# Features of later blocks turned by VectorE and transfers instead of TensorE

### What is the reference?

```python
def phi(x):                                     # 8 x 8 products = 64 features of a head
    a = np.einsum('rd,bhsd->bhsr', S1, x)
    b = np.einsum('rd,bhsd->bhsr', S2, x)
    return np.einsum('bhsi,bhsj->bhsij', a, b).reshape(*x.shape[:-1], r * r)
q_p, k_p = (phi(q), phi(k))
kv, z = np.einsum('bhsf,bhsd->bhfd', k_p, v), np.sum(k_p, axis=2)
x = np.einsum('bhsf,bhfd->bhsd', q_p, kv) / (np.einsum('bhsf,bhf->bhs', q_p, z)[..., None] + 1e-06)
...
xn = x / np.sqrt(np.mean(x * x, axis=-1, keepdims=True) + 1e-06) * rms_g
g, val = xn @ w_gate, xn @ w_val
x = (g / (1.0 + np.exp(-g)) * val) @ w_out
...
logits = x @ phi       # then softmax over tokens feeds the slots, relu(slots @ w1) @ w2 is
                       # the slots' output, and softmax over slots brings it back to tokens
```

### What does the change do?

For blocks 3 to 8 the eight (block 8: four) transposes on TensorE and the two copies by ScalarE into `qpT` are gone. VectorE transposes 32 x 32 squares of `qp` into `qZ` in two instructions, and 16 transfers on the sync queue put the squares into `qpT`, of which there are now two. Queries, projections and features of these blocks are made two blocks ahead instead of one. The buffer `hTz` shares its memory with the new ones and is cleared later. Two of VectorE's steps move to other chunks: the keys' transposes from 2, 3, 8 to 3, 6, 8, the logits' from 7 to 6.

```diff
...
         qp = area3[:, 0, :].rearrange("p (t f) -> p t f", t=HT)
-        qpT = area3[:, 1, :].rearrange("p (n w) -> p n w", n=HP)
+        NF = 3
+        area5 = sb("area5", [P, 2 * HT * H * FT])
+        qZ = area5[:, 0:HT * H * FT].rearrange("p (f n t u) -> p f n t u", n=HP, t=HT, u=NS)
+        qpT = [x.rearrange("p (n w) -> p n w", n=HP) for x in (area3[:, 1, :], area5[:, HT * H * FT:])]
         den = sb("den", [P, HT * H])
...
-            for b in range(1, B):
-                for j in range(max(2 * b - 5, 0), 2 * b - 3):
-                    tokens_of(j)
+            def features_of(jn):
+                sp.wait_ge(s_nd_ps, jn - 1)
+                sp.wait_ge(s_qZ_ready, jn + 1 - NF)
+                for f in range(P // NS):
+                    for x in range(P // NS):
+                        sp.dma_start(qpT[jn % 2][f * NS:(f + 1) * NS, :, :].rearrange("p n (t x u) -> p (n t) x u", t=HT, u=NS)
+                                     [:, :, x, :],
+                                     qZ[x * NS:(x + 1) * NS, f, :, :, :].rearrange("p n t u -> p (n t) u")).then_inc(s_qZ_stored, 16)
+            def load_queries(b):
                 sp.wait_ge(s_qT_ready, 2 * b)
...
                     by_head(q_in, q[b], h, s_q_loaded)
-            tokens_of(2 * B - 5)
+            load_queries(1)
+            load_queries(2)
+            features_of(NF)
+            tokens_of(0)
+            features_of(4)
+            tokens_of(1)
+            load_queries(3)
+            features_of(5)
+            tokens_of(2)
+            features_of(6)
+            tokens_of(3)
...
             sp.dma_start(w1_sb, w1.rearrange("e d f -> d e f")).then_inc(s_w1_loaded, 16)
+            features_of(7)
+            tokens_of(4)
             sp.wait_ge(s_wg_lo, NG)
...
-            for j in range(2 * B - 4, NY):
+            features_of(NB)
+            for j in range(5, NY):
                 tokens_of(j)
...
                     pool.memset(slotZ[:, :], 0.0)
-                    pool.memset(hTz[:, :, :, :], 0.0).then_inc(done, 1)
                     pool.memset(ones[:, :], 1.0).then_inc(done, 1)
...
-                        pool.wait_ge(done, 9 + n)
+                        pool.wait_ge(done, 8 + n)
                         pool.affine_select(out=rep[:, :], in_=rep[:, :], compare_op=ALU.not_equal, fill=1.0, base=NS * n,
...
             inverse_rms(NB)
+            pool.wait_ge(s_nd_ps, NB + 1)
+            pool.memset(hTz[:, :, :, :], 0.0).then_inc(done, 1)
             for j in (NB - 2, NB - 1, NB):
...
                     step(j, c)
-                    if c == 2 and not last:
+                    if c == 2 and j + 1 < NF:
                         features_T(j + 1)
...
-            def queries_T(jn, half, b):
+            def queries_T(jn):
+                half, b = jn % 2, jn // 2
                 if jn == NB:
...
                 nt = width(jn) // P
-                if later(HP * jn):
+                if later(HP * jn) and jn <= NF:
                     dve.wait_ge(s_qpT_ps, HP * jn)
...
                                   a_ij, over_i(b_sb[:, :, :], nt * H), ALU.mult).then_inc(s_qp_ready, 1)
+            def feature_squares(jn):
+                nt = width(jn) // P
+                dve.wait_ge(s_qp_ready, jn + 1)
+                if later(jn - NF):
+                    dve.wait_ge(s_qZ_stored, FD * (jn - NF))
+                for n in range(HP):
+                    ins = dve.transpose(qZ[:, :, n, 0:nt, :].rearrange("p f t u -> p t f u"),
+                                        qp[:, 0:nt, :].rearrange("p t (n f d) -> p t n f d", n=HP, d=NS)[:, :, n, :, :])
+                ins.then_inc(s_qZ_ready, 1)
...
                         key_products(NG * keys_in(j) + c - 10)
-                    if c in (2, 3, 8) and keys_in(j):
-                        keys_T(NG * keys_in(j) + (2, 3, 8).index(c))
+                    if c in (3, 6, 8) and keys_in(j):
+                        keys_T(NG * keys_in(j) + (3, 6, 8).index(c))
                     if c == 2 and not first and keys_in(j - 1):
                         head_moments(keys_in(j - 1))
-                    if c == 0 and not last:
-                        queries_T(j + 1, odd ^ 1, nb)
+                    if c == 0 and j + 1 < NF:
+                        queries_T(j + 1)
+                    if c == (5 if j + 2 == NF else 0) and NF <= j + 2 <= NB:
+                        queries_T(j + 2)
                     step(j, c)
-                    if c == 1 and not last:
+                    if c == 1 and j + 1 < NF:
                         features(j + 1)
-                    if c == 9 and 0 <= j - 1 < NY:
+                    if c == (8 if j + 2 == NF else 1) and NF <= j + 2 <= NB:
+                        features(j + 2)
+                    if c == (9 if j + 2 == NF else 6 if j + 2 == NF + 1 else 2 if keys_in(j) else 3) and NF <= j + 2 <= NB:
+                        feature_squares(j + 2)
+                    if c == (10 if j + 2 == NF else 9) and 0 <= j - 1 < NY:
                         finished_blocks(j - 1)
...
                         split_x(j + 1, odd ^ 1)
-                    if c == (2 if last else 7) and not first:
+                    if c == (2 if last else 6) and not first:
                         logits(j - 1)
...
                 keys_T(g)
-            queries_T(0, 0, 0)
+            queries_T(0)
             for g in range(NG - 1):
...
                 pe.wait_ge(s_qT_ready, jn + 1)
-                if later(2 * jn):
-                    pe.wait_ge(s_x_ready, 2 * jn)
-                if later(jn - 2):
-                    pe.wait_ge(s_logit_ready, jn - 2)
+                ahead = 1 if jn > NF else 0
+                if later(2 * (jn - ahead)):
+                    pe.wait_ge(s_x_ready, 2 * (jn - ahead))
+                if later(jn - 2 - ahead):
+                    pe.wait_ge(s_logit_ready, jn - 2 - ahead)
                 for t in range(width(jn) // P):
...
-                pe.wait_ge(s_qpT_ready, HP * jn + HP)
+                if jn < NF:
+                    pe.wait_ge(s_qpT_ready, HP * jn + HP)
+                else:
+                    pe.wait_ge(s_qZ_stored, FD * (jn + 1 - NF))
+                if NF <= jn < NB:
+                    pe.wait_ge(s_qp_ready, jn + 2)
                 pe.wait_ge(s_kv_ready, min(b + 1, B))
...
                             moments_of = kv[:, b if whole else 2 * t + x, hp, :]
-                            ins = mm(bk[rows, col], qpT[:, hp, tok], moments_of)
+                            ins = mm(bk[rows, col], qpT[jn % 2][:, hp, tok], moments_of)
                 ins.then_inc(s_nd_ps, 1)
...
                                 moments(keys_in(j - 1))
-                            projections(j + 1)
+                            if j + 1 < NF:
+                                projections(j + 1)
+                            elif j + 2 <= NB:
+                                projections(j + 2)
+                        if c == 8 and j + 2 == NF:
+                            projections(j + 2)
                         if c == 9 and keys_in(j):
...
                     if not last:
-                        if c == 2:
+                        if c == 2 and j + 1 < NF:
                             features_T(j + 1)
...
```

More of the change, by code:

```diff
@@ L180, in fused_attention_moe @@
         comb_e = logit[:, 0:NT, :]
-        hTz = sb("hTz", [P, E, FC, NS])
+        assert E * FC * NS == 2 * HT * H * FT
+        hTz = area5[:, :].rearrange("p (e c s) -> p e c s", e=E, c=FC)
         s_out = sb("s_out", [P, P])
@@ L229, in fused_attention_moe @@
         s_qpT_ps = sem("qpT_ps")
+        s_qZ_ready = sem("qZ_ready")
+        s_qZ_stored = sem("qZ_stored")
         s_qpT_ready = sem("qpT_ready")
@@ L257, in fused_attention_moe @@
         NY = NB - 1
-        YD = 16 * (P // NS) * (P // NS)
+        YD = FD = 16 * (P // NS) * (P // NS)
         s_logit_ready = sem("logit_ready")
@@ L497, in features_T @@
                             act.wait_ge(s_nd_ps, jn)
-                    act.activation(qpT[:, hp, 0:width(jn)], (bank_a, bank_c)[hp][:, 0:width(jn)], ACT.Copy)\
+                    act.activation(qpT[jn % 2][:, hp, 0:width(jn)], (bank_a, bank_c)[hp][:, 0:width(jn)], ACT.Copy)\
                         .then_inc(s_qpT_ready, 1)
```

### Where does the old version spend its time?

The page is one execution under the profiler, slowest core; times in us unless marked ns, Lnnn a source line. Parts: engine busy times, 40 slices in busy tenths (PEclk is TensorE's granted clock), DMA queues, the critical chain, the costliest instruction groups (busy, mean ns, idle before and its releaser), DMA issues.

```text
span 304.3 us, 6596 instructions
## 1 busy us (share of the span) xinstructions
PE 291.7 (96%) x2595; PEld 238.0 (78%) x2595; DVE 223.0 (73%) x428; ACT 165.7 (54%) x314; POOL 29.8 (10%) x50
## 2 busy tenths in 40 slices
PE   7789999999999999999999999999999999999983
PEld 7677788888888887888888878887888778797572
DVE  4746977976887879768877797688678767975414
ACT  2565665645656556446565564465546556557422
POOL 1266001000100010003400100020010000000000
PEclk9999999999999999999999999999999999999997
DMA  7999400000013000100130001999300100010007
GB/s 191 324 223 221 101 2 1 2 0 2 0 17 72 19 0 13 28 0 2 16 87 4 0 15 24 380 373 312 68 10 0 26 11 0 13 24 2 2 4 293
DMA packets 34928, 21.94 MB, mean 72 GB/s; under 512 B 19537, under 2 KB 31570, under 8 KB 34898
## 3 DMA queue, kind: packets, MB, share of 16 engines
q1 hardware_dynamic: 34610, 21.23, 26.0%
q10 hardware_dynamic: 288, 0.30, 0.4%
HBM read 17.45 MB, written 2.23 MB: 65 GB/s over the span
## 4 chain that ended last, share of the span: by engine, by line
PE 85%; DVE 4%; DMA 4%; SPq 2%; ACT 2%; issue 2%; DVEq 0%; ACTq 0%
PE bank L956 81%; DMA area<-in_moe_w_out 4%; PE bank L995 2%; PE bank L1029 1%; DVE hl L813 1%; SPq L341 1%; DVE area L948 1%; DVE hid L807 1%; ACT woh L594 1%; DVE area L725 0%; PE bank L1107 0%; DVE cmax_a L864 0%; DVE area L699 0%; PE bank L1042 0%; SPq L347 0%
## 5 line engine op out<-in xcount | busy, mean ns | idle before, releaser
L807 DVE TENSOR_TENSOR hid<-bank,silu 128x512 f32<-128x512 f32 (+1 forms) x108 | 71.0, 658 | 48.2 <-PE bank L956 25.9
L545 ACT ACTIVATE silu<-bank 128x512 f32<-128x512 f32 (+1 forms) x108 | 62.0, 574 | 67.2 <-PE bank L956 66.3
L813 DVE TENSOR_TENSOR hl<-hid,hh 128x512 fp32r<-128x512 f32 (+1 forms) x108 | 71.1, 658 | 0.0
L553 ACT ACTIVATE hh<-hid 128x512 fp32r<-128x512 f32 (+1 forms) x108 | 65.0, 602 | 4.3 <-DVE hid L807 4.3
L956 PE MATMUL bank<-xh,wgh 128*128 128x512 f32 (+1 forms) x108 | 42.9, 397 | 1.8 <-DVE xl L776 1.3
L956 PE MATMUL bank<-hh,woh 128*128 128x512 f32 (+1 forms) x108 | 43.5, 402 | 0.0
L956 PE MATMUL bank<-xh,wvh 128*128 128x512 f32 (+1 forms) x108 | 41.1, 380 | 0.0
L956 PE MATMUL bank<-xh,wvl 128*128 128x512 f32 (+1 forms) x108 | 41.1, 380 | 0.0
L956 PE MATMUL bank<-hh,wol 128*128 128x512 f32 (+1 forms) x108 | 41.1, 380 | 0.0
L956 PE MATMUL bank<-xh,wgl 128*128 128x512 f32 (+1 forms) x108 | 41.0, 380 | 0.0
L956 PE MATMUL bank<-hl,woh 128*128 128x512 f32 (+1 forms) x108 | 40.9, 378 | 0.0
(11 more groups left out here) (147 smaller groups left out, 345.7 us busy)
## 6 DMA issues: line engine op xcount, KB each, us to landing
area<-in_moe_w SPq DMA_DIRECT2D x1, 4096.0 KB, 13.6
area<-in_moe_w SPq DMA_DIRECT2D x8, 512.0 KB, 7.2
q_in<-in_q SPq DMA_DIRECT2D x16, 128.0 KB, 2.8
y_nat<-in_v SPq DMA_DIRECT2D x4, 512.0 KB, 7.1
out<-area SPq DMA_DIRECT2D x8, 256.0 KB, 2.2
area<-in_k SPq DMA_DIRECT2D x14, 128.0 KB, 5.9
y_nat<-area SPq DMA_DIRECT2D x112, 16.0 KB, 1.8
area<-in_moe_w_gate SPq DMA_DIRECT2D x1, 768.0 KB, 7.0
```

The lines of the kernel that those rows point to most:

```text
L545: act.activation(silu[n][:, 0:w], gate_b[n][:, 0:w], ACT.Silu).then_inc(s_silu_ready, 1)
L553: act.activation(hh[m % NH][:, 0:w], hid[m % 2][:, 0:w], ACT.Copy).then_inc(s_hh_ready, 1)
L807: dve.tensor_tensor(hid[n][:, 0:w], val_b[n][:, 0:w], silu[n][:, 0:w], ALU.mult).then_inc(s_hid_ready, 1)
L813: dve.tensor_tensor(hl[m % NH][:, 0:w], hid[m % 2][:, 0:w], hh[m % NH][:, 0:w].bitcast(F32), ALU.subtract).then_inc(s_hl_ready, 1)
```

### How fast was the old version?

| what | before |
|---|---|
| time, median of 3 runs | 306.15 us (305.89 to 306.91) |
| the profiled execution, its span | 306.57 us, 304.3 us |
| granted TensorE clock, mean | 0.994 |
| TensorE busy | 291.7 us, 96% |
| VectorE busy | 223.0 us, 73% |
| ScalarE busy | 165.7 us, 54% |
| share of the chain that ended last: TensorE | 85% |
| of it line 995 (transposes of the features) | 2% |
| transfers y_nat<-area (112 of 16 KB), issue to landing | 1.8 us |

### What was predicted before the run?

TensorE was taken to set the pace in blocks 0 to 7. 306.15 us before, less 4.8 us of removed transposes, plus 0.3 us of stops, gave 301.65, rounded to 301.7 us; 8 times in 10 between 300.8 and 303.8 us.

### Did it help?

The edit hardly moved the run time (-0.47%).

| | time, median | span of the profiled execution | ratio to before, 95% interval |
|---|---|---|---|
| before | 305.65 us (8 runs) | 304.3 us | |
| changed | 304.62 us (303.21 to 305.18, 8 runs) | 301.8 us | 0.9953 [0.9932, 0.9975] |

By the ratio the change makes the kernel 1.4 us faster (0.0047 x 305.65; 0.8 to 2.1 us by the interval); the two medians alone lie 1.03 us apart. The forecast was 4.4 us. The two profiled executions took 306.57 and 304.61 us, 1.96 us apart.

The account below looks back on a forecast made before the run.

Parts of the forecast that it names:

- TensorE sets the pace from block 0 to block 7: Blocks 0 to 7: TensorE bounds the time, busy 31.00 of 31.00 us in block 4's window, VectorE 24.49 us.
- 4.8 us leave TensorE's program: Features' transposes removed: 0.87 us in each of blocks 3 to 7, 0.44 us in block 8, all on the path.
- VectorE carries 1.4 us more per block and stays under TensorE: Two added VectorE transposes of 0.705 us per block: about 25.9 us of work in about 30 us.
- The sync queue holds the transfers: Features come 11.4 us after the squares; tokens and features together take 19.2 us of issues per block, which fits.
- The rival that forecast a slower kernel through this queue: Six feature batches each 1 us late at attention behind weights or tokens: 307.4 us; slower given chance 0.04.
- I allow 0.3 us for such stops.: TensorE stops, mainly block 2, chunk 6, where key step, two squares, normalising and logits meet: 0.3 us added.

Follow-up runs that it names:

- both edits: Changed kernel with the keys' transposes back at chunks 2, 3, 8 and block 4's squares at chunk 8 instead of 6: 302.23 us, ratio 0.9871.
- the two moves alone: Kernel before with only the keys' transposes moved to chunks 3, 6, 8 and the logits' step to chunk 6: 307.10 us, ratio 1.0022.
- keys back: Changed kernel with the keys' transposes back at chunks 2, 3, 8, squares left in place: 303.55 us, ratio 0.9922.
- squares later: Changed kernel with block 4's squares at chunk 8 of block 2 instead of chunk 6, keys at 3, 6, 8: 303.38 us, ratio 0.9908.

### Why the prediction missed

The forecast was 301.7 us; the changed kernel takes 304.6 us. Both lie on the faster side, but two thirds of the gain were missing.

**TensorE sets the pace from block 0 to block 7: right for the kernel before the change.** It is busy 31.00 of 31.00 us in the window over block 4 of the kernel before.

**4.8 us leave TensorE's program: right.** Eight transposes had 0.87 us of the chain in each of five blocks, block 8's four 0.44 us. Where nothing stops, the blocks became shorter by that: from the normalised tokens' transposes of block 2 to those of block 3 it was 32.08 us before and 31.27 us after, from block 4 to block 5 32.07 and 31.25 us. With the keys' steps put back to their old chunks and block 4's squares moved behind the normalising, the seven intervals from the transposes of block 0 to those of block 7 are together 4.57 us shorter than before.

**VectorE carries 1.4 us more per block and stays under TensorE: right.** A square of 128 x 512 took 0.67 us (median), two of them 1.29 us, and in the window over block 4 VectorE went from 24.49 to 25.60 us of 31. The Trainium skill, VectorE: DVE Perf Modes, section The three transpose paths, says that VectorE's transpose gives 32 x 32 blocks only, not a full 128 x 128; the trace agrees in so far as the kernel moves the squares of each of these six blocks by 16 transfers of its own, 96 in all.

**The sync queue holds the transfers: right, but with less to spare than forecast.** The features' issues took 0.61 us each and landed after 2.0 us (median). For block 3 the forecast gave 16 us from the squares to their use and 11.4 us for the transfers. The trace shows 100.19 - 87.25 = 12.9 us from the squares' end to their use, and the features landed at about 99.2 us: 1.0 us to spare, not 4.6. The batch of block 7 was issued behind the 4 MB of the experts' weights and its slowest transfer took 8.4 us to land; it was wanted 11 us after it had landed (219.7 and 208.5 us). TensorE waited for none of them. The rival that forecast a slower kernel through this queue did not come about.

**The step that failed: "I allow 0.3 us for such stops."** Measured they cost about 2.5 us: with the keys' steps back at chunks 2, 3, 8 and block 4's squares moved from chunk 6 to chunk 8 the kernel took 302.23 us, 0.9871 of the time before, against 0.9953 for the change as made (0.0082 x 306 = 2.5 us). The medians alone give 2.4 us, the marks in the traces 1.78 us in the seven intervals and 0.57 us in block 0. That is the main cause of the small gain: VectorE's new and moved steps stand ahead of the normalising of the next block's tokens, and TensorE stops for them, not for the hidden product. The forecast had named block 2 as the crowded one, where these steps meet at chunk 6, but it took the 0.3 us from no row. Two things were wrong in the step.

- The slack was read at the wrong wait. The forecast took VectorE's idle 1.20 us before a hidden product, which waits for ScalarE, as room, and the gated layer does run three chunks ahead of the output matmuls. The tokens' path has no such lead: attention's division, ScalarE's squares, the sum, the power on GpSimd and the normalising follow each other, and TensorE wants the result at chunk 7 of the same block. In block 2 of the kernel before it was done at 107.74 us, 0.37 us before TensorE's first transpose. A key step of 0.85 us and two squares of 1.29 us together were put into that path; TensorE stood for 1.33 us by the profile, and the stretch from the division to the transposes grew from 6.30 to 7.79 us.
- The moved key step was given no price outside the crowded block 2. It stands at chunk 6 in blocks 0, 2 and 4, and there alone, in the kernel before with only the keys' and logits' steps moved, it makes TensorE's weight loads wait 2.0 us in three stops; that kernel measured 0.7 us slower, which by itself is not clear of noise (1.0022, interval 0.9998 to 1.0046). Put back within the changed kernel it gave 303.55 us instead of 304.62; the squares moved alone gave 303.38 us.

VectorE's load as such cost little: with both edits, and the same work on VectorE, block 4 alone kept 0.2 us, where VectorE turned to attention's result 0.59 us after the matmuls had ended (0.05 us before the change).

The Trainium skill, PSUM — Partial Sum Buffer, section Engine vs sequencer instructions, says that the queues of ScalarE, VectorE and GpSimd are strictly first in, first out. The traces agree: in block 2 the normalising is ready to start when GpSimd's power is done (106.12 + 1.01 = 107.13 us), but starts at 109.05 us, after the 0.67 us of a hidden product's part and the 1.29 us of the squares which stand ahead of it in the program.

What stays open: the stops in blocks 0, 2 and 4 and the removed transposes leave 2.2 us of gain by the marks of one profiled execution each, and the ratio says 1.4 us (0.8 to 2.1). The two profiled executions themselves took 306.57 and 304.61 us, 1.96 us apart, while executions of the changed kernel alone lie from 303.21 to 305.18 us; so the 0.8 us may be scatter, but that is not shown. The kernel with both edits gained 3.9 us (2.8 to 5.0) of the 4.8, and 4.57 us between the marks of blocks 0 and 7; in its profiled execution the end of the kernel took longer than before (last section). The logits' move was not tried apart from the keys', but the kernel with both edits keeps it and shows the stretches of before in blocks 0 and 2 (6.04 and 6.30 us), so it does not cause these stops.

### What carries over to other kernels?

Before a step is put into an in-order engine's program, find for each later step behind it who waits for it and with how much to spare; idle time of the engine elsewhere says nothing about that. Here 24.49 of 31 us of load became 25.60, which cost TensorE 0.2 us at most in that block, and block 2's stop went when the squares came two chunks later and the key step earlier. Count the stop of every block in which a moved step stands, also of the blocks that the main edit does not touch.

### What did the runs show that was not expected?

In the profiled executions the end of the kernel takes back part of what the stages before it gain. In the kernel with both edits VectorE's last product ends at 293.87 + 1.11 = 294.98 us and the span at 300.1 us, 5.1 us later; before it was 300.63 and 304.3 us, 3.7 us. Transfers of the last block's output, two of ten (KB each, median us to landing), before and with both edits:

```profile
out<-area SPq DMA_DIRECT2D x2, 64.0 KB, 2.1
```

```profile
out<-area SPq DMA_DIRECT2D x2, 64.0 KB, 3.8
```

In the other profiled executions the stretch from VectorE's last product to the end of the span was 3.1 us (the two moves alone), 3.9 (the change as made), 4.2 (keys back) and 4.5 us (squares later). With one execution each it is not shown what sets it.
